# First loads reordered, the first expert's weights split in pieces beside the attention steps, dense blocks of 384 tokens

## What was changed

The first loads are put in another order: the first gates, then gates, q and k of every batch, with each v one batch behind. The embeddings' broadcast is loaded only on the slow path, and the squared norms come from a matmul of ones with the transposed embeddings. The first expert's weights are loaded in ten pieces behind the loads of steps 0 to 9, and split in twelve pieces of 512 columns, the high part by ScalarE in steps 7 to 18, the low part by GpSimd in steps 10 to 21. VectorE's preparation is spread over steps 2, 4, 5, 7, 8, 9 and 20; the first mask goes ahead of the third decay. Before the first scores TensorE makes 36 transposes of the identity that nobody reads. Eleven steps are unrolled ahead of the loop, not three. Dense blocks are 384 tokens (8 blocks in all for each expert, not 6), with three subtiles each.

```diff
...
 GATE_MIN, GATE_MAX = 0.7, 1.25
-BLK = 512
+BLK = 384
 HALVES = 2
...
+        w_raw = sb(ctx, "w_raw", [P, KT * FF + FT * MODEL])
+        w_hi = sb(ctx, "w_hi", [P, KT * FF + FT * MODEL], F32R)
+        w_lo = sb(ctx, "w_lo", [P, KT * FF + FT * MODEL], F32R)
+        w1_raw, w1_hi, w1_lo = (w[:, 0:KT * FF].rearrange("p (k f) -> p k f", k=KT) for w in (w_raw, w_hi, w_lo))
+        w2_raw, w2_hi, w2_lo = (w[:, KT * FF:].rearrange("p (g n) -> p g n", g=FT) for w in (w_raw, w_hi, w_lo))
         ident = sb(ctx, "ident", [P, P])
...
         p_kst, p_yt, p_delta, p_x = bank[4], bank[5], bank[6], bank[7]
+        p_emb = bank[6][:, PAIRS * HR:PAIRS * HR + PAIRS * E1]
+        p_warm = bank[7][:, 0:P]
         p_rank, p_slot = bank[6], bank[7]
         t_x, t_h, t_ht, t_y = bank[0], [bank[1], bank[2]], [bank[3], bank[4]], bank[5]
-        d_h, d_y = bank[0:4], bank[4:8]
+        d_h, d_y = bank[0:4], bank[4:4 + SUB]
...
         CONSTS = 10
+        PARTS = 12
+        PART = (KT * FF + FT * MODEL) // PARTS
+        FIRST_PART, LAG = 7, 3
+        WARM = 36
         BANKS = 4
...
-        PEEL, TURNS = 3, 4
+        PEEL, TURNS = 11, 2
...
                 sp.dma_start(inp[b][:, 0:2 * W], qka[b, c, :, 0:2 * W]).then_inc(in_ready[b], 16)
-                sp.dma_start(vin[b][:, :], v[b, c]).then_inc(in_ready[b], 16)
-
-            load(0, 0)
+                sp.dma_start(vin[b][:, :], v[b, c]).then_inc(v_ready[b], 16)
+
             sp.dma_start(gate0[:, :, :], first).then_inc(first_loaded, 16)
-            load(1, 0)
-            sp.dma_start(emb_sb[:, :, :].rearrange("p e d -> p (e d)"),
-                         emb.rearrange("(o e) d -> o (e d)", o=1).to_broadcast([P, E1 * MODEL])).then_inc(emb_loaded, 16)
-            load(2, 0)
-            load(3, 0)
+            for b in range(B):
+                sp.dma_start(inp[b][:, 2 * W:3 * W + 1], gated[b, 0]).then_inc(gates_loaded[b], 16)
+                sp.dma_start(inp[b][:, 0:2 * W], qka[b, 0, :, 0:2 * W]).then_inc(in_ready[b], 16)
+                if b >= 1:
+                    sp.dma_start(vin[b - 1][:, :], v[b - 1, 0]).then_inc(v_ready[b - 1], 16)
             sp.dma_start(turn[:, :, 2 * D:XW], emb_t).then_inc(const_loaded, 16)
             sp.dma_start(tau_sb[:, :], tau.to_broadcast([P, 1])).then_inc(const_loaded, 16)
-            sp.dma_start(w1_raw[:, :, :], w1a[0].rearrange("(k p) f -> p k f", p=P)).then_inc(w1_loaded, 16)
-            sp.dma_start(w2_raw[:, :, :], w2a[0].rearrange("(g p) n -> p g n", p=P)).then_inc(w2_loaded, 16)
-            sp.dma_start(pw[:, :, :], probs.rearrange("(n p) e -> p n e", p=P)).then_inc(pw_loaded, 16)
+            sp.dma_start(vin[B - 1][:, :], v[B - 1, 0]).then_inc(v_ready[B - 1], 16)
...
                     load(b, c + 1)
+                    at = c * B + b
+                    if at < 2 * KT:
+                        k, cols = at // 2, slice(at % 2 * (FF // 2), (at % 2 + 1) * (FF // 2))
+                        sp.dma_start(w1_raw[:, k, cols], w1a[0][k * P:(k + 1) * P, cols]).then_inc(w1_first, 16)
+                    elif at < 2 * KT + FT // 2:
+                        g = 2 * (at - 2 * KT)
+                        sp.dma_start(w2_raw[:, g:g + 2, :],
+                                     w2a[0][g * P:(g + 2) * P, :].rearrange("(g p) n -> p g n", p=P)).then_inc(w2_first, 16)
+                    elif at == 2 * KT + FT // 2:
+                        sp.dma_start(pw[:, :, :], probs.rearrange("(n p) e -> p n e", p=P)).then_inc(pw_loaded, 16)
+            sp.wait_ge(w1_first, 16 * 2 * KT)
+            sp.wait_ge(w2_first, 16 * FT // 2)
+            sp.sem_inc(w1_loaded, 16)
+            sp.sem_inc(w2_loaded, 16)
...
             with sp.If(gates_bad), nc.allow_non_contiguous_dma(reason="slow path"):
+                sp.dma_start(emb_sb[:, :, :].rearrange("p e d -> p (e d)"),
+                             emb.rearrange("(o e) d -> o (e d)", o=1).to_broadcast([P, E1 * MODEL])).then_inc(emb_loaded, 16)
                 with sp.Fori(0, B) as b, sp.Fori(0, PAIRS) as a, sp.Fori(0, 2) as g:
...
             def step(n, b, c, least):
-                pool.wait_ge(in_ready[b], c * 32 + 32)
+                pool.wait_ge(in_ready[b], c * 16 + 16)
                 pool.wait_ge(decay_ready, n + 1)
...
                                    ALU.mult).then_inc(oper_ready, 1)
+                if FIRST_PART + LAG <= least < FIRST_PART + LAG + PARTS:
+                    part = bass.ds((n - (FIRST_PART + LAG)) * PART, PART)
+                    pool.wait_ge(part_hi, n - (FIRST_PART + LAG - 1))
+                    pool.tensor_tensor(w_lo[:, part], w_raw[:, part], w_hi[:, part].bitcast(F32),
+                                       ALU.subtract).then_inc(part_lo, 1)
...
-
-            for k in range(KT):
-                pool.wait_ge(w1_hi_done, k + 1)
-                last = pool.tensor_tensor(w1_lo[:, k, :], w1_raw[:, k, :], w1_hi[:, k, :].bitcast(F32), ALU.subtract)
-                last.then_inc(w1_lo_done, 1)
-            pool.wait_ge(w1_lo_done, KT)
+            pool.wait_ge(part_lo, PARTS)
+            pool.sem_inc(w1_lo_done, KT)
+            pool.sem_inc(w2_lo_done, W2_PARTS)
             pool.sem_inc(w1_split, 1)
-            for u in range(W2_PARTS):
-                pool.wait_ge(w2_hi_done, u + 1)
-                part = slice(u * W2_PART, (u + 1) * W2_PART)
-                last = pool.tensor_tensor(w2_lo[:, part, :], w2_raw[:, part, :], w2_hi[:, part, :].bitcast(F32),
-                                          ALU.subtract)
-                last.then_inc(w2_lo_done, 1)
-            pool.wait_ge(w2_lo_done, W2_PARTS)
             pool.sem_inc(w2_split, 1)
...
-            def outputs(n, b, least):
+            def outputs(n, b, c, least):
                 j = least % 2
...
                 pe.wait_ge(probs_ready, n + 1)
+                pe.wait_ge(v_ready[b], c * 16 + 16)
                 for h in range(H):
...
                     pe.wait_ge(delta_used, n)
+                if least == 3:
+                    pe.wait_ge(emb_squared, 1)
+                    pe.matmul(p_emb, ones_f[:, :], emb_sq[:, :, :].rearrange("p a e -> p (a e)"), start=True, stop=True)
                 for h in range(H):
...
             pe.wait_ge(consts, CONSTS)
+            for _ in range(WARM):
+                pe.transpose(p_warm, ident[:, :], ident[:, :])
             front(0, 0, 0)
...
                     pe.matmul(p_kst[0:1, 0:1], bad[:, :], ones_f[:, 0:1], start=True, stop=True).then_inc(range_sum, 1)
-                outputs(n, b, least)
+                outputs(n, b, c, least)
                 if least < CARRY:
...
                         for k in range(KT):
-                            pe.matmul(o[:, :], w1_hi[:, k, w], xt_hi[:, k, cols], start=(k == 0), stop=False)
...
+                            pe.matmul(o[:, 0:BLK], w1_hi[:, k, w], xt_hi[:, k, cols], start=(k == 0), stop=False)
...
             check_gates(0, 0, 0, 0)
-            copy_kst(0, 0)
             check_gates(1, 1, 0, 1)
+            act.wait_ge(consts, CONSTS)
             for g in range(2):
...
                            accum_out=under[:, STEPS:STEPS + 1]).then_inc(gates_checked, 1)
-            act.wait_ge(emb_loaded, 16)
-            for e in range(E1):
-                act.activation(squares[:, :], emb_sb[:, e, :], ACT.Square, accum_out=emb2[:, 0, e:e + 1]
-                               ).then_inc(emb_squared, 1)
-                act.wait_ge(emb_squared, e + 1)
-            act.activation(embn[:, :, :], emb2[:, :, :], ACT.Sqrt).then_inc(emb_root, 1)
+            copy_kst(0, 0)
...
                     copy_kst(n + 1, least + 1)
-                elif least < CARRY - 1 + KT:
-
-                    act.wait_ge(w1_loaded, 16)
-                    w1_high(slice(least - (CARRY - 1), least - (CARRY - 1) + 1))
                 if least >= 1:
...
                     check_gates(n + 2, (b + 2) % B, c + (b + 2) // B, least + 2)
+                if FIRST_PART <= least < FIRST_PART + PARTS:
+                    act.wait_ge(w1_first, 16 * 2 * KT)
+                    if least >= FIRST_PART + 4:
+                        act.wait_ge(w2_first, 16 * FT // 2)
+                    part = bass.ds((n - FIRST_PART) * PART, PART)
+                    act.copy(w_hi[:, part], w_raw[:, part]).then_inc(part_hi, 1)
+                if least == 5:
+                    act.wait_ge(emb_known, 1)
+                    act.activation(embn[:, :, :], emb2[:, :, :], ACT.Sqrt).then_inc(emb_root, 1)
+
             def w1_high(part=slice(0, KT)):
...
             act.activation(norm[:, :], norm2[:, :], ACT.Sqrt).then_inc(root_ready, 1)
-            act.wait_ge(w2_loaded, 16)
-            w2_high()
+            act.wait_ge(part_hi, PARTS)
+            act.sem_inc(w1_hi_done, KT)
+            act.sem_inc(w2_hi_done, W2_PARTS)
             act.wait_ge(shift_ready, 1)
...
                         act.wait_ge(dh_ready, g * FT + (f + 1))
```

(114 more changed lines are left out.)

## The computation

```python
for t in range(S):                                   # S = 768, state 48x48 for each of 4*8 heads
    state = alpha[:, :, t, :, None] * state + einsum('bhd,bhe->bhde', k[:, :, t], v[:, :, t])
    y[:, :, t] = einsum('bhd,bhde->bhe', q[:, :, t], state)
x = y as (3072, 384)
# layer 2: one of 8 experts for each token (384 -> 1024 -> 384)
xn = x / (norm(x) + 1e-6); en = expert_emb / (norm(expert_emb) + 1e-6)
logits = xn @ en.T / tau; idx = argmax(logits); gate_w = softmax(logits)[idx]
x = gate_w * (relu(x @ w1[idx]) @ w2[idx])
# layer 3: all of 4 experts for every token
p = domain_probs / (sum(domain_probs) + 1e-9)
out = sum over e of p[:, e] * (relu(x @ w1[e]) @ w2[e])
```

## Baseline

| what | value |
|---|---|
| median of 3 runs | 1271.24 us (1270.9 to 1271.94) |
| profiled execution | 1271.57 us, span 1269.9 us |
| TensorE (PE) busy | 1205.7 us, 95% of the span |
| VectorE (DVE), ScalarE (ACT), GpSimd (POOL) busy | 504.7, 397.2, 136.6 us |
| chain that ended last | PE 91%, DVE 3%, DMA 2%, ACT 1%, issue 1%, SPq 1% |
| PE busy from 0 to 20 us | 4.22 us |
| PE busy from 130 to 180 us | 21.34 us |
| PE busy from 500 to 800 us | 300.00 us |

### One profiled run, no edit

How to read it: one execution, slowest core, us unless ns; L and a number is a source line. 1 busy time by engine, 2 the same in 40 slices (tenths; PEclk the granted TensorE clock), 3 DMA queues, 4 the chain that set the end, 5 groups by cost and what they waited for, 6 DMA issues and landing times.

```text
span 1269.9 us, 20159 instructions
## 1 busy us (share of the span) xinstructions
PE 1205.7 (95%) x7357; PEld 1085.8 (86%) x7358; DVE 504.7 (40%) x833; ACT 397.2 (31%) x765; POOL 136.6 (11%) x128
## 2 busy tenths in 40 slices
PE   4999559999999789999999999999999999999998
PEld 4898449999999778899999999988888889999997
DVE  5999763443444333242232233224243224223321
ACT  5667414554554432131121122123122112112111
POOL 3445421221221100000000000000000000000000
PEclk9999869999999989999999999999999999999999
DMA  9777222344244241011011011011001101300000
GB/s 300 262 242 251 77 92 87 137 145 140 87 167 167 82 159 65 25 51 51 1 50 50 0 50 50 0 50 52 1 1 51 49 1 50 124 0 0 25 25 25
DMA packets 50964, 102.86 MB, mean 81 GB/s; under 512 B 7184, under 2 KB 32784, under 8 KB 50784
## 3 DMA queue, kind: packets, MB, share of 16 engines
q1 hardware_dynamic: 42304, 84.28, 19.7%
q0 software_dynamic: 3520, 10.82, 2.5%
q10 hardware_dynamic: 5088, 7.08, 1.6%
HBM read 87.42 MB, written 14.75 MB: 80 GB/s over the span
## 4 chain that ended last, share of the span: by engine, by line
PE 91%; DVE 3%; DMA 2%; ACT 1%; issue 1%; SPq 1%; POOL 0%; ACTq 0%; DVEq 0%; POOLq 0%
PE bank L749 11%; PE bank L750 11%; PE bank L751 11%; PE bank L764 10%; PE bank L766 10%; PE bank L765 10%; PE bank L658 3%; PE bank L660 3%; PE bank L670 3%; PE bank L659 3%; PE bank L672 3%; PE bank L671 3%; PE bank L681 2%; PE bank L566 1%; PE bank L549 1%; PE bank L575 1%
## 5 line engine op out<-in xcount | busy, mean ns | idle before, releaser
L983 ACT ACTIVATE act_hi<-bank 128x512 fp32r<-128x512 f32 x192 | 114.9, 598 | 583.9 <-PE bank L751 583.9
L764 PE MATMUL bank<-w_hi,act_hi 128*128 128x384 f32 x768 | 258.5, 337 | 0.0
L766 PE MATMUL bank<-w_hi,act_lo 128*128 128x384 f32 x768 | 258.1, 336 | 0.0
L765 PE MATMUL bank<-w_lo,act_hi 128*128 128x384 f32 x768 | 258.1, 336 | 0.0
L749 PE MATMUL bank<-xt_hi,w_hi 128*128 128x512 f32 x576 | 228.4, 396 | 2.9 <-DVE xt_lo L1405 2.9
L750 PE MATMUL bank<-xt_lo,w_hi 128*128 128x512 f32 x576 | 228.0, 396 | 0.0
L751 PE MATMUL bank<-xt_hi,w_lo 128*128 128x512 f32 x576 | 227.8, 395 | 0.0
L1432 DVE SCALAR_TENSOR_TENSOR act_lo<-bank,act_hi 128x512 fp32r<-128x512 f32 x192 | 132.2, 689 | 163.8 <-ACT act_hi L983 163.8
L764 PEld LDWEIGHTS bank<-w_hi,act_hi 128*128 128x128 f32 x768 | 144.4, 188 | 1.1
L765 PEld LDWEIGHTS bank<-w_lo,act_hi 128*128 128x128 f32 x768 | 144.4, 188 | 0.9
L766 PEld LDWEIGHTS bank<-w_hi,act_lo 128*128 128x128 f32 x768 | 144.4, 188 | 0.0
(11 more groups left out here) (185 smaller groups left out, 1338.9 us busy)
## 6 DMA issues: line engine op xcount, KB each, us to landing
inputs<-qka SPq DMA_DIRECT2D x24, 512.0 KB, 4.0
w_raw<-w1a SPq DMA_DIRECT2D x8, 1536.0 KB, 7.5
w_raw<-w2a SPq DMA_DIRECT2D x8, 1536.0 KB, 6.7
w_raw<-w1b SPq DMA_DIRECT2D x8, 1536.0 KB, 6.7
w_raw<-w2b SPq DMA_DIRECT2D x8, 1536.0 KB, 7.0
inputs<-gated SPq DMA_DIRECT2D x24, 256.5 KB, 2.8
vin<-v SPq DMA_DIRECT2D x24, 256.0 KB, 4.2
x_rows<-x_sb ACTq DMA_DIRECT2D x24, 192.0 KB, 2.3
```

The source lines that it names most:

```text
L764: pe.matmul(o, act_hi[:, f, r], w2_hi[:, f, :], start=(f == 0), stop=False)
L765: pe.matmul(o, act_hi[:, f, r], w2_lo[:, f, :], start=False, stop=False)
L766: last = pe.matmul(o, act_lo[:, f, r], w2_hi[:, f, :], start=False, stop=(f == FT - 1))
L983: act.activation(act_hi[:, f, :], d_h[f % BANKS][:, :], ACT.Relu).then_inc(dh_hi, 1)
```

## A guess before measuring

TensorE was taken to bound the steady attention steps and the dense stage, loads and VectorE the seams between stages. The terms summed as 8 - 2 + 15 + 4 + 1 = 26 us off: 1245 us, range 1238 to 1253.

## On the chip

About level: a run takes 0.47% less time than it did.

With the change the kernel took 1266.17 us (median of 5 runs, 1263.88 to 1268.29), the kernel before 1271.94 us beside it: ratio 0.9953, 95% interval 0.9943 to 0.9964. That is 5.8 us less, where 26 were forecast. The profiled execution took 1267.65 us, its span is 1265.9 us.

The account below looks back on a forecast made before the run.

Parts of the forecast that it names:

- the first charge: Steps 2 to 9: VectorE's casts and root, about 7 us against 0.35 us of slack a step, cost 2 us.
- Both statements: Attention steps: VectorE's about 7 us of added work costs 2 us; the weight pieces fit ScalarE and GpSimd.
- Start: Up to the score matmuls of step 4: shorter load queue and earlier mask bring them near 29.5, 8 us off.
- Seam: Last attention scores to first expert's matmul: mask earlier, TensorE warm, VectorE free of GpSimd's splitting; together 15 us off.
- Two terms: At the seam: 8.4 us for the mask's wait and 2 for warm TensorE; 5 us for tiny VectorE operations.
- Dense stage: Third stage: 4608 matmuls of 384 columns save 4 us, three instead of four subtiles at the ends another 1 us.

## Review

### Why the prediction was wrong

The direction was right, the size was not: 5.8 us less, and 26 were forecast.

**The main cause: the steps in which the moved work was put lost 12.65 us, and 2 were forecast.** The work went from stretches where it was exposed into attention steps that TensorE paces at 5.06 us, and most of the steps became 5.4 to 6.8 us. From the score matmuls of step 4 to those of step 23 the changed kernel took 107.55 us, the kernel before 94.90. The prediction set 7 us of added work on VectorE against 0.35 us of slack a step and charged 2 us, and it put the weight pieces at nothing because they fit ScalarE and GpSimd. By its own figures the first charge was low: eight steps of slack cover 2.8 of the 7 us, which leaves 4.2. Both statements were about load, and load was not the limit:

- Steps 4 to 13. VectorE's preparation stood where GpSimd had just begun its products, and an operation that takes 0.17 us alone took 1.1 to 1.2, since it could end only with GpSimd's; the 17 operations took 11.8 us. With the same operations put where GpSimd is idle, they took 2.9 us and these steps 48.26, not 52.35, and the kernel 1262.2 us, ratio 0.9915 to the kernel before, not 0.9953.
- Steps 13 to 23. GpSimd's piece of the low weights (1.27 us) held total, VectorE's product of 4 elements a partition (0.93 us instead of 0.17), and total leads through a scan to GpSimd's next product: a ring of waits of 5.42 us. ScalarE's copy of the high weights (0.60 us) stood ahead of its copy of yt, the attention's output that TensorE waits to turn into rows of x: a second ring of 5.44 us. With the piece out of the first ring, 54.28 us for ten steps; with ScalarE's copy out of the second, 55.16; with both out, 51.75, at 5.06 us in seven of the ten, where the changed kernel took 55.20. That kernel with both out, which has the preparation moved too, took 1258.6 us, ratio 0.9892: by the ratios 7.8 us more off than the change had by itself.

So the room was there for most of the work, and the forecast had the places wrong. But that best kernel still took 101.19 us from step 4 to step 23, 6.3 more than the kernel before, so half of the loss is not undone. Its trace shows where most of it lies, and no run took these parts away: ScalarE's early square root with its table load (1.28 and 0.21 us), for which TensorE waited 0.8 us; one step of 7.26 us, in which VectorE waited 1.49 us for the load of gates and then 1.17 us went to an operation beside GpSimd's piece; and the weights' shares (the scaling of the domain probabilities, moved to step 20), with which the last step took 6.12 us instead of 4.62.

**Start: right.** The forecast was 8 us off by the score matmuls of step 4; it was 7.3 (37.27 to 29.93), and 7.3 to 9.1 in the profiles of the variants. The forecast laid it to the loads no longer queued behind the embeddings and weights, and to the mask ahead of the third decay; no run took these apart. The clock was at its upper level for the first scores (16 matmuls in 1.16 us, 2.08 before), and at its lower one between 16 and 18 us, in the outputs of step 0.

**Seam: 10.9 us for 15.** Two terms. Behind the last turning matmuls, the tiny operations on VectorE lost their company on GpSimd: 27.56 us to the first expert's matmul became 23.15, 4.4 for the 5 forecast. Ahead of them the whole hole between the last scores and their mask, 8.4 us, and 2 for the clock were taken as gain. But TensorE still has the outputs of two steps and three turns of x to make, each turn behind a copy of ScalarE: from the last scores to the last turning matmuls it took 10.5 us, and 17.0 before, a gain of 6.5 and not 10.4. And in this execution the clock did not stay up: the weights' shares held VectorE (1.25 us for one of them, again beside a product of GpSimd), TensorE waited 1.85 us for the mask, and its last scores took 1.70 us instead of 1.16. The wait of 1.8 to 1.9 us stands in the profiles of all variants, but in two of them the clock stayed up behind it, and there the same stretch took 8.95 us: a gain of 8.1. So even with the clock up this term was 2.3 us too large, and the clock is the other 1.5.

**Dense stage: the term was about right, and one profile hid it.** Forecast were 5 us off. With blocks of 512 put back in the changed kernel the ratio is 0.9987 instead of 0.9953: the blocks of 384 bring 4.3 us, an estimate of 2.4 to 6.2 with both intervals. In the profiled executions the stage took the same 818.6 us, and TensorE's granted clock fell to its lower level for most of the 4 us behind the middle in one and not in the other; it did so in an execution with blocks of 512 as well. Profiles with blocks of 384 and no fall took 815.9 to 816.7 us, 1.9 to 2.7 less than the kernel before. Two single executions could not show a difference of this size.

**Sparse stage.** It took 1.7 us more (a tile 9.59 us, 9.50 before), which nothing had forecast. Joining the weights' tensors in the kernel before left a tile at 9.50, and with blocks of 512 in the changed kernel it stayed at 9.59. What does it stays open.

By stretches of the profiles, the forecast and the measurement part by 10.7 us in the steps, 4.1 at the seam, 5.0 in the dense stage (by the profiles without the fall, 1.9 to 2.7 of it the clock of that execution), 1.7 in the sparse stage and 0.7 at the start.

### What to carry to other kernels

Before work is moved into the slack of a loop, find the place in the loop, not only the engine: what runs beside it at that moment, and who waits for the instruction behind it. An engine that is busy 70% of a step (GpSimd here, 3.8 of 5.4 us) can still close a ring of waits that is longer than the step was. If one ring is opened and nothing changes, look for a second of the same length before the theory is dropped; and a few microseconds in a long stage are read from repeated times, not from two profiles.

### What the runs showed of the hardware

- In the changed kernel, VectorE's small operations with both inputs in SBUF (total, the product of 8 elements), and its casts and operations with a constant, ended with GpSimd's running operation where they began 0.1 us or more behind its start: 0.9 to 1.3 us for 0.15 to 0.23 us of work. A cast of one element a partition (0.15 us), reciprocals (0.15 to 0.20 us) and a reduction with its input in PSUM (0.18) kept their length beside such products, and so did the product of state with one input in PSUM (0.42).
- The fall of the granted clock at the middle of the dense stage, behind a stretch of 4 us in which TensorE was busy for 1.0 to 1.5 us, came in four of ten profiles. Kernels with blocks of 384 had 815.9 to 816.7 us for the stage without it, 818.3 to 819.2 with it: 1.6 to 3.3 us. From TensorE's first transposes there to its first up matmul, the profiles with the fall show 3.17, 3.18, 2.87 and 4.64 us, those without it 3.17 twice and 2.86 or 2.87 four times. The Trainium skill, page "TensorE: Matmul & The Clock Gate", section "HAM oscillation — how this bites in real kernels", tells of a matmul kernel whose clock fell at every one of its waits for a load; here waits of the same length were followed by a fall in some executions and not in others.
- At the end of attention TensorE's wait of 1.8 to 1.9 us was followed by a fall of the clock in some profiles and not in others too: the stretch from the last scores to the last turning matmuls took 8.95 us in two profiles of the variants and 10.5 in the others.
